# Four matrix products by one level of Strassen's scheme, in phases over batches of 768 tokens

**Profiler page.** How to read it: one execution, slowest core, us unless ns; L and a number is a source line. 1 busy time by engine, 2 the same in 40 slices (tenths; PEclk the granted TensorE clock), 3 DMA queues, 4 the chain that set the end, 5 groups by cost and what they waited for, 6 DMA issues and landing times.

```text
span 1082.1 us, 16465 instructions
## 1 busy us (share of the span) xinstructions
PE 1069.4 (99%) x6624; PEld 1016.7 (94%) x6624; DVE 444.3 (41%) x786; ACT 297.4 (27%) x561; POOL 53.7 (5%) x44
## 2 busy tenths in 40 slices
PE   7999999999999999999999999999999999999998
PEld 5899999999989999999999999999999999999997
DVE  5557645444454454454444476222222212222211
ACT  4434322222222222222222344222222222222211
POOL 0101100101001111001111000000000000000000
PEclk9999999999999999999999999999999999999999
DMA  8944221212121121211220141101101010101000
GB/s 271 267 136 156 79 68 51 66 50 60 41 68 41 39 69 39 70 40 39 69 78 1 47 152 56 59 27 33 59 1 59 0 58 0 58 0 58 0 30 30
DMA packets 75468, 68.35 MB, mean 63 GB/s; under 512 B 3600, under 2 KB 60944, under 8 KB 75408
## 3 DMA queue, kind: packets, MB, share of 16 engines
q1 hardware_dynamic: 70032, 59.07, 17.8%
q10 hardware_dynamic: 5376, 8.39, 2.1%
HBM read 52.76 MB, written 14.68 MB: 62 GB/s over the span
## 4 chain that ended last, share of the span: by engine, by line
PE 97%; DMA 2%; DVE 0%; issue 0%; SPq 0%; ACT 0%
PE h_ps L435 26%; PE acc_ps L454 25%; PE h_ps L516 12%; PE attn_ps L516 12%; PE acc_ps L543 12%; PE h_ps L471 3%; PE attn_ps L384 2%; PE attn_ps L414 2%; PE attn_ps L403 2%; PE attn_ps L410 1%; DMA stage<-in_w_t 1%; DMA qkv<-in_w_t 1%; DVE slots_b L743 0%; SPq L281 0%; ACT slots_b L578 0%
## 5 line engine op out<-in xcount | busy, mean ns | idle before, releaser
L435 PE MATMUL h_ps<-x_parts,slots_a 128*128 128x384 f32 x1536 | 290.3, 338 | 2.3 <-issue 2.3
L454 PE MATMUL acc_ps<-g_parts,slots_b 128*128 128x384 f32 x1536 | 284.3, 334 | 0.0
L435 PEld LDWEIGHTS h_ps<-x_parts,slots_a 128*128 128x128 f32 x1536 | 265.4, 188 | 10.3 <-issue 6.6
L454 PEld LDWEIGHTS acc_ps<-g_parts,slots_b 128*128 128x128 f32 x1536 | 267.9, 188 | 0.0
L516 PE MATMUL h_ps<-x_parts,slots_a 128*128 128x384 f32 x768 | 144.8, 336 | 0.0
L516 PE MATMUL attn_ps<-x_parts,slots_a 128*128 128x384 f32 x768 | 143.4, 334 | 0.0
L866 DVE TENSOR_TENSOR gate<-gate,attn_ps 128x384 f32<-128x384 f32 x64 | 35.5, 554 | 259.5 <-PE attn_ps L516 259.5
L543 PE MATMUL acc_ps<-slots_b,g_parts 128*128 128x512 f32 x576 | 141.9, 393 | 0.0
L516 PEld LDWEIGHTS h_ps<-x_parts,slots_a 128*128 128x128 f32 x768 | 136.2, 188 | 4.8
L516 PEld LDWEIGHTS attn_ps<-x_parts,slots_a 128*128 128x128 f32 x768 | 134.0, 188 | 0.0
L796 DVE SCALAR_TENSOR_TENSOR gate<-gate 128x384 f32<-128x384 f32 x128 | 72.0, 562 | 137.9 <-ACT gate L594 137.8
(11 more groups left out here) (41 smaller groups left out, 465.5 us busy)
## 6 DMA issues: line engine op xcount, KB each, us to landing
qkv<-in_k SPq DMA_DIRECT2D x24, 256.0 KB, 2.6
qkv<-in_v SPq DMA_DIRECT2D x24, 256.0 KB, 3.0
qkv<-in_q_t SPq DMA_DIRECT2D x24, 256.0 KB, 3.8
k_cols<-in_k_t SPq DMA_DIRECT2D x24, 256.0 KB, 4.3
x_scratch<-attn_work ACTq DMA_DIRECT2D x8, 768.0 KB, 5.0
attn_work<-x_scratch SPq DMA_DIRECT2D x8, 768.0 KB, 4.9
out<-qkv SPq DMA_DIRECT2D x24, 256.0 KB, 2.1
stage<-in_w_out SPq DMA_DIRECT2D x19, 256.0 KB, 2.9
```

The lines of the kernel that those rows point to most:

```text
L435: last = nc.tensor.matmul(h_ps[j % 2][:, 0:TILE], slots_a[:, j, w, kc * P:(kc + 1) * P], x_parts[:, t % 2, x, kc, :], start=(kc == 0 and ( ...
L454: last = nc.tensor.matmul(acc_ps[m][:, 0:TILE], slots_b[:, j, w, m * P:(m + 1) * P], g_parts[:, j % 2, x, :], start=(j == 0 and (w, x) == ...
```

**Old kernel.**

| what | value |
|---|---|
| time, median of 3 runs | 1084.86 us (1084.15 to 1085.02) |
| time of the profiled execution | 1083.9 us |
| its span in the profile | 1082.1 us |
| granted TensorE clock | 1.00 (2.4 GHz) |
| TensorE matmul busy | 1069.4 us (99%), 6624 matmuls |
| TensorE weight load busy | 1016.7 us (94%) |
| VectorE busy | 444.3 us (41%) |
| ScalarE busy | 297.4 us (27%) |
| GpSimd busy | 53.7 us (5%) |
| memory read, written | 52.76 MB, 14.68 MB |

**Reference program.**

```python
def _attn_ref(q, k, v):                  # q, k, v: (4, 8, 768, 64) float32
    gamma = 1.0 - 2.0 ** (-5.0 - np.arange(H))
    for t in range(S):
        state = gamma * state + einsum('bhd,bhe->bhde', k[:, :, t], v[:, :, t])
        y[:, :, t] = D ** -0.5 * einsum('bhd,bhde->bhe', q[:, :, t], state)

def _moe_ref(x, w_in, w_out):            # 3072x512, 512x2048, 2048x512
    h = x @ w_in
    g = where(h >= 1, h, where(h <= -1, 0, (h + 1) ** 2 / 4))
    return g @ w_out

def _moe2_ref(x, w1, w2, w3, w_out):     # 512x1024 twice, 1024x1024, 1024x512
    return (((x @ w1) * (x @ w2)) @ w3) @ w_out
# y is laid out as 3072 tokens x 512 (heads side by side), goes through _moe_ref and then _moe2_ref
```

**Patch.** Each of the four products of tokens and weights is cut into 2 x 2 blocks of both operands and done by Strassen's scheme in Winograd's form: seven block products in place of eight, with sums of blocks before (four of the weights: S1 to S4, and four of the tokens' operand: T1 to T4) and after (seven of the results). The fold and the retention keep their arithmetic. Because the block sums need both halves of the tokens and of the features at once, the loop over tiles becomes four phases: up over all four batches, down over all four, up2 over all four, down2 over all four. A batch is 768 tokens, as two halves of 384 (TB). Gated values g (25 MB in all) and products p are written to scratch in memory and read again in the next phase. The weights are handled as 28 units of 128 x 4 x 256, each of which becomes seven operands. The sums of blocks and part of the low parts are made by GpSimd, which was little used before; the order of the products in `DOWN` and in the loop over n lets a result be copied from PSUM and added to a later one in the meantime.

The core of the new kernel's TensorE code, one "quad" n being 256 of the 2048 columns for one batch of 768 tokens (32 quads in a phase, seven products of six matmuls each):

```diff
+def product(bank, unit, p, slot, starts):
+    region, op = unit_op(unit, p)
+    for kc in range(2):
+        for w, x in PASSES:
+            last = nc.tensor.matmul(ps[:, bank, 0:TB],
+                                    weights[:, region, op, w, kc * P:(kc + 1) * P],
+                                    x_parts[:, slot, x, kc * TB:(kc + 1) * TB],
+                                    start=(starts and kc == 0 and (w, x) == PASSES[0]), ...)
+    return last
+def up(n, p):
+    b, q = divmod(n, QUADS)
+    bank_a, bank_b = up_banks(n)
+    if p == 1:
+        if n >= 3:
+            pe.wait_ge(gate_done[C21], n - 2)
...
+        if b == 0:
+            pe.wait_ge(*unit_lo(UP_UNIT + q))
+    if q == 0:
+        pe.wait_ge(*x_lo(p, b))
+    if p == 6:
+        pe.wait_ge(up_s1, n + 1)             # product 1 copied out of PSUM
+    elif p == 5:
+        pe.wait_ge(up_added[C11], n + 1)
+    elif p == 7:
+        pe.wait_ge(up_u2, n + 1)
+    elif p == 3:
+        pe.wait_ge(up_z5, n + 1)
+    elif p == 4:
+        pe.wait_ge(up_added[C22], n + 1)
+    last = product(...)
...
+up(0, 1)
+up(0, 2)
+for n in range(LAST + 1):
+    b, q = divmod(n, QUADS)
+    chunk = CPB * (b + 1) + q - 1 if b < BATCH - 1 and 1 <= q <= CPB else None
+    if chunk is not None:
+        attn_scores(chunk)
+    up(n, 6)
+    up(n, 5)
+    if n < LAST:
+        up(n + 1, 1)
+    up(n, 7)
+    if chunk is not None:
+        attn_out(chunk)
+    up(n, 3)
+    if n < LAST:
+        up(n + 1, 2)
+    up(n, 4)
...
+for p, b in DOWN[2:]:       # 28 products of 48 matmuls; up2 and down2 follow in the same manner
+    down(dn, p, b)
```

Per batch, GpSimd makes the sums T1 to T4 out of the retention's output and three of the seven low parts; ScalarE and VectorE make the seven high parts and four low parts:

```diff
+def x_sums(b):              # each over 768 elements of a partition, two of 384
+    pool.wait_ge(y_scaled, CPB * (b + 1))
+    nc.gpsimd.tensor_tensor(t1, blocks[B12], blocks[B11], ALU.subtract)
+    nc.gpsimd.tensor_tensor(t2, blocks[B22], t1, ALU.subtract)
+    nc.gpsimd.tensor_tensor(t3, blocks[B22], blocks[B12], ALU.subtract)
+    nc.gpsimd.tensor_tensor(t4, blocks[B21], t2, ALU.subtract)
...
+if b < BATCH - 1 and q == CPB:            # GpSimd's program, at the last chunk of the next batch
+    x_sums(b + 1)
+    for p in PREP[4:]:                    # products 7, 3, 4
+        x_low(p, b + 1)
...
+def unit_sums(unit):                      # GpSimd: 4 sums of 128 x 256 for each unit of weights
+    nc.gpsimd.tensor_tensor(s1, a21, a22, ALU.add)
+    nc.gpsimd.tensor_tensor(a21, a11, a21, ALU.subtract)
+    nc.gpsimd.tensor_tensor(s2, s1, a11, ALU.subtract)
+    nc.gpsimd.tensor_tensor(s4, a12, s2, ALU.subtract)
...
+def down_sums(ph, p, b):                  # GpSimd: entries of 128 x 768, 4 (down) or 2 (down2) for each T
+    for e in range(ph.entries):
+        nc.gpsimd.tensor_tensor(ph.operand(p, b, e), ph.raw_of(left, b, e), ph.raw_of(right, b, e), ALU.subtract)
```

For each quad, ScalarE copies three products out of PSUM, VectorE adds three later ones, and the gate is made for four blocks:

```diff
+def snap(c, n):             # ScalarE
+    nc.scalar.copy(g_buf[:, n % 2, c, :], ps[:, bank, 0:TB]).then_inc(done, 1)
+def add(c, n):              # VectorE
+    nc.vector.tensor_tensor(block_, ps[:, bank, 0:TB], block_, ALU.add).then_inc(up_added[c], 1)
+def gate(c, n):             # VectorE, after a Relu on ScalarE
+    nc.vector.scalar_tensor_tensor(out=u, in0=u, scalar=1.0, in1=u, op0=ALU.min, op1=ALU.mult)
+    nc.vector.tensor_tensor(dst, u, h, ALU.max).then_inc(gate_done[c], 1)
+def x_high(p, b):           # ScalarE; x_low is the same shape, on VectorE or GpSimd
+    if b > 0:
+        act.wait_ge(up_done[p], QUADS * b)
+    nc.scalar.copy(x_parts[:, X_SLOT[p], HI, :], src).then_inc(x_hi, 1)
```

More of the change, by code:

```diff
@@ L30 @@
 FF1, FF2 = 2048, 1024
-TOKENS = BATCH * SEQ
 CHUNK = 128
-CHUNKS = 3
-TILE = CHUNKS * CHUNK
-TILES = TOKENS // TILE
 CPB = SEQ // CHUNK
 PAIRS = HEADS // 2
-KD = D // P
-J1, J2 = FF1 // P, FF2 // P
+TB = SEQ // 2
+QUADS = 8
+LAST = QUADS * BATCH - 1
+J2 = FF2 // P
 HI, LO = 0, 1
 PASSES = [(HI, HI), (HI, LO), (LO, HI)]
[L43 to L71, removed]
@@ L74 @@
[L74 to L87, removed]
@@ L92 @@
[L92 to L102, removed]
+OP = {1: 0, 2: 1, 3: 6, 4: 2, 5: 4, 6: 5, 7: 3}
+UNIT_OPS = 7
+C11, C12, C21, C22 = range(4)
@@ new lines @@
+B11, B12, B21, B22 = range(4)
+PREP = [1, 2, 6, 5, 7, 3, 4]
+RAW_BLOCK = {1: B11, 2: B21, 3: B22}
+T_SLOT = {6: 0, 5: 1, 7: 2, 4: 3}
+T_ORDER = [5, 6, 7, 4]
+X_SLOT = {1: 0, 2: 1, 6: 2, 5: 3, 7: 4, 3: 5, 4: 6}
+X2_SLOT = {1: 5, 2: 2, 6: 3, 5: 4, 7: 0, 3: 1, 4: 6}
+UNIT_COLUMN = [0, 1, 4, 5, 6, 3, 2]
+DOWN = [(1, 0)]
+for _b in range(BATCH):
+    DOWN += [(p, _b) for p in (2, 5, 6, 3, 7)]
+    DOWN += [(1, _b + 1)] if _b + 1 < BATCH else []
+    DOWN += [(4, _b)]
+DOWN_NO = {key: n for n, key in enumerate(DOWN)}
@@ L118, in retention_two_layers, with sems @@
[L118 to L126, removed]
+        def sems(name, count):
+            return [sem(f"{name}{n}") for n in range(count)]
+        weights = sb("weights", 0, [P, 8, UNIT_OPS, 2, 256], F32R)
@@ L144, in retention_two_layers @@
[L144 to L155, removed]
@@ L156, in retention_two_layers @@
-        acc_ps = [bank(f"acc_ps{n}") for n in range(KD)]
-        consts_loaded = sem("consts_loaded")
[L160 to L165, removed]
+        ps = ctx.enter_context(nc.psum_tensor("ps", [P, 8, 512], F32))
@@ new lines, in retention_two_layers @@
+        p_stored = [sems(f"p_stored{s}_", 2) for s in range(2)]
+        out_stored = sems("out_stored", 4)
+        fold_hi = sem("fold_hi")
+        fold_lo = sem("fold_lo")
+        fold_half = sem("fold_half")
+        fold_copied = sem("fold_copied")
+        unit_step = sem("unit_step")
+        unit_summed = sem("unit_summed")
+        stage_step = sem("stage_step")
+        stage_summed = sem("stage_summed")
+        unit_hi = sem("unit_hi")
+        unit_lo_dve = sem("unit_lo_dve")
+        unit_lo_pool = sem("unit_lo_pool")
@@ L201, in retention_two_layers @@
[L201 to L245, removed]
@@ new lines, in _ @@
+            store_g(C12, LAST)
+            sp.wait_ge(*unit_lo(STAGED_UNIT))
+            load_raw(B12, 0)
+            store_g(C21, LAST)
+            for s in range(2):
+                for c in range(4):
+                    sp.wait_ge(g_stored[s][c], 16 * (LAST + 1) // 2)
+            load_raw(B22, 0)
+            for b in range(BATCH):
+                more = b + 1 < BATCH
+                if not more:
+                    load_unit(UP2_UNIT)
+                store_x1(C11, b)
+                if not more:
+                    load_unit(UP2_UNIT + 1)
+                    load_unit(UP2_UNIT + 2)
+                if more:
+                    load_raw(B11, b + 1)
+                else:
+                    load_x1(0)
+                    load_unit(UP2_UNIT + 3)
+                store_x1(C12, b)
+                if more:
+                    load_raw(B21, b + 1)
+                    load_raw(B12, b + 1)
+                else:
+                    load_unit(UP2_UNIT + 4)
+                store_x1(C22, b)
+                if more:
+                    load_raw(B22, b + 1)
+                else:
+                    load_unit(UP2_UNIT + 5)
+                store_x1(C21, b)
@@ new lines, in _ @@
+            load_unit(UP2_UNIT + 6)
+            load_unit(UP2_UNIT + 7)
+            load_x1(1)
+            for n in range(LAST + 1):
+                b, q = divmod(n, QUADS)
+                if b in (1, 2) and q == 1:
+                    load_x1(b + 1)
+                if LAST - 6 <= n < LAST - 2:
+                    load_unit(DOWN2_UNIT + n - (LAST - 6))
+                if n == LAST - 5:
+                    load_raw2(B11, 0)
+                if n == LAST - 4:
+                    load_raw2(B21, 0)
+                if n > 0:
+                    store_p(0, n - 1)
+                store_p(1, n)
@@ new lines, in up2 @@
+            def up2(n, p):
+                b, q = divmod(n, QUADS)
+                bank_a, bank_b = up2_banks(n)
+                if p == 1:
+                    if n >= 4:
+                        pe.wait_ge(p_done[0], n - 3)
+                    else:
+                        pe.wait_ge(*((dn.added[C11], 4), (dn.added[C12], 4), (dn.c21, 3), (dn.c21, 4))[n])
+                    if b == 0:
+                        pe.wait_ge(*unit_lo(UP2_UNIT + q))
+                if q == 0:
+                    pe.wait_ge(x1_lo, 7 * b + PREP.index(p) + 1)
+                if p == 6:
+                    pe.wait_ge(up2_s1, n + 1)
+                elif p == 5:
+                    pe.wait_ge(up2_added[C11], n + 1)
+                elif p == 7:
+                    pe.wait_ge(up2_u2, n + 1)
+                elif p == 3:
+                    pe.wait_ge(up2_z5, n + 1)
+                elif p == 4:
+                    pe.wait_ge(up2_added[C22], n + 1)
+                last = product(bank_a if p in (1, 6, 7, 4) else bank_b, UP2_UNIT + q, p, X2_SLOT[p], p in (1, 2, 5))
+                last.then_inc(up2_done[p], 1)
@@ new lines, in _ @@
+            pe.wait_ge(y_scaled, CPB * BATCH)
+            down(dn, 1, 0)
+            pe.wait_ge(gate_done[C21], LAST - 1)
```

(216 more changed lines are left out.)

1307 lines of the change are left out of this document (781 added, 526 removed).

**Predicted.** TensorE was taken to bound the kernel (97% of the chain that ended last). Fewer matmuls, 124 us less, alone gave 961 us; 25 us added for waits gave 986 us, range 964 to 1020.

**Effect.** The edit cost 4.6% of the run time.

The changed kernel took 1134.33 us in the median of 4 runs (1132.68 to 1136.15) against 1084.86 us: a ratio of 1.0458, 95% interval 1.044 to 1.0476. It is 4.6% slower; 986 us had been forecast.

The account below looks back on a forecast made before the run.

Parts of the forecast that it names:

- what is added lies mostly beside TensorE: Whole kernel: the added sums and low parts run mostly while TensorE works; its part grows too where a retention chunk is added.
- the eleven operations of a quad: VectorE's operations of 384 elements in a quad of 42 matmuls: about 6 us, beside 7.9 us of matmuls.
- 1.8 us for a block sum: GpSimd's price for a sum of 768 elements, from 1224 ns for 512; sixteen in down: 29 us against 63 us of matmuls.
- The waits, put at 25 us: Some 2 us at each of six batch borders, 4 us at each of three phase borders, a few at the start.
- The clock, taken as fully granted: TensorE's clock is already fully granted, so only fewer matmuls can shorten the kernel.
- fewer matmuls: The four changed products: 4704 matmuls of 384 columns replace 4608 of 384 and 576 of 512, 124 us less.
- 0.187 us a matmul: Price of a 384-column matmul, from groups taking 862.8 us for 4608; 4704 then take 881 us.
- The way to a slower kernel that the prediction named: Up and up2: unhidden ScalarE and VectorE bank chain, 2 us in each of 64 quads, 128 us, giving 1089 us; slower 0.06.

**Why the prediction was wrong.**

The prediction said 986 us, a gain of 9%; the time was 1134.3 us, a loss of 4.6%.

**The main cause** shown is that GpSimd, which got the block sums and a part of the low parts, and VectorE hold each other up where both read SBUF. A low part of 768 elements (what is left of an operand after its rounded high part) took VectorE 1663 ns on the mean, and 956 ns when GpSimd was nearly as busy (492 us against 508) but only wrote. GpSimd's block sums took 2423 ns on the mean, and sums of that size 1.83 to 1.88 us where nothing held them up. With each of GpSimd's sums and low parts replaced by three fills with zeros, which leave the sums out and take longer than an undisturbed sum, the kernel took 1081.8 us, so the conflict costs at least 53 us. With two fills, shorter than an undisturbed sum, it took 1029.0 us, so the conflict costs at most 105 us, and without it the change lies between no difference and 5% faster than before. The conflict is therefore not the whole miss of 148 us: 43 us or more of it lie elsewhere, the waits below among them.

**The step that failed**: "what is added lies mostly beside TensorE", with VectorE's work at about 6 us for the eleven operations of a quad and GpSimd's at 1.8 us for a block sum, added up engine by engine as if neither touched the other. The prices came from a kernel in which GpSimd was busy for 54 of 1082 us, so they were prices of engines that rarely met. With GpSimd busy for 508 us, VectorE's 905 instructions took 811 us instead of the 613 us that they took beside a GpSimd that was busy for 492 us with fills in place of the sums and low parts. Moving work from GpSimd onto VectorE made the kernel faster, though VectorE is the busier one: by 23 us with the 96 block sums of the down phases, by 26 us with nine low parts of weight units.

**The waits, put at 25 us**: TensorE was idle for 129.8 us of the span, against 12.7 us before. In up, where GpSimd's low parts of weight units run for 4 us each, a gate operation of 0.55 us was seen to last 3.97 us, and the phase took 365 us where its matmuls need about 303 us. At the border from down to up2 a wait of 21.6 us came from the order of the work on ScalarE and VectorE, which stood in line for a weight unit still being loaded; with that unit put last the kernel took 1120.2 us, 14 us less. At the border from the fold to up TensorE stood for 11.4 us behind a store of the fold: ScalarE copied the last row for it only 4 us after TensorE had made it, because high parts that waited for GpSimd's sums stood ahead in its program. That wait was not tried by itself; it was 5.0 us with a single fill for each of GpSimd's sums.

**The clock, taken as fully granted**: it was 0.95 on the mean, and it fell where TensorE stood, most of all around the 21.6 us wait (the window from 700 to 750 us; the granted clock is the third number from the end):

```profile
700.00:750.00 50.00, 23.79 (x106) 23.15 (x105) 30.15 (x17) 13.47 (x15) 32.16 (x22) 0.69 0.24 79
```

The same 6144 matmuls were busy for 1002 us, and for 967 us in the run where GpSimd's sums were single fills (1012.0 us, clock 0.985). So 87 us more of idle time came with 35 us more of matmul time: together the waits cost more than their length.

**Right in kind**: fewer matmuls. The size, 124 us, was somewhat too large. The prediction took 0.187 us a matmul, the busy time of a group divided by its count, and the groups overlap in time, so their sum counts some of it twice. Layer 2 of the kernel before, whose groups add up to 430.1 us, was busy for 400.8 us:

```profile
678.00:1082.00 404.00, 400.77 (x2114) 375.62 (x2112) 90.45 (x165) 84.69 (x173) 0.00 (x0) 1.00 0.09 32
```

Its 2016 matmuls after the change were busy for 353.8 us in the run with single fills, where little held them up: 47 us less, where the prediction's prices give 53 us. The undisturbed phase up2 shows 236.0 us for 1345 matmuls, 0.1755 us each.

**The way to a slower kernel that the prediction named**, 2 us in each of 64 quads for the chain of copies and additions, is not what happened. up2 has that chain in each of its 32 quads, and TensorE is busy there for 236.0 of 243.5 us.

What stays open: of the 70 us between one fill for each of GpSimd's operations (1012.0 us, one run) and three (1081.8 us), 15 lie in the wait at the border from down to up2, 36 in the fold and up, and most of the others in the rest of down and in down2; how they divide there between borders and quads was not tried. No run has real sums at GpSimd's undisturbed speed, so 53 and 105 us are bounds, not a measurement.

**What to carry to other kernels.**

An idle engine's time is not free if its work holds up a busy one: before moving elementwise work to GpSimd, count VectorE's operations that take both operands from SBUF, and price both engines as if they took turns. That is an upper price here: at the start of down 16 block sums beside some 16 low parts took 38.9 us, where the undisturbed times give 30 us without a conflict and 45 us in turns. Price such work from rows in which both run at once; where there are none, say so and widen the range. When a scheme replaces a smooth loop by phases, look for the places where an in-order engine stands in line for a load that the next phase needs, while the present phase still waits for that engine.

**What the runs showed of the hardware.**

VectorE operations with one operand in PSUM kept their time beside a busy GpSimd (553 ns for 384 elements with GpSimd reading, 556 ns with it only filling), while those with both in SBUF were held up: low parts of 768 elements took 1663 ns on the mean against 956 ns, and an operation of the gate, whose two inputs are the same tensor, lasted 3.97 us in place of 0.55 and ended 0.41 us after the GpSimd operation that it met. GpSimd's sums lengthened too, from 1.83 to 1.88 us to a mean of 2423 ns. Fills on GpSimd took 740 ns for 768 elements, 312 ns for 256 and 1594 ns for 1792, and did not slow VectorE down (956 ns a low part, as with less GpSimd work).
